# Probability rows normalised in the third slot, and first weights loaded slot by slot

**Profiler page.** One profiled execution on the slowest core, in us unless ns is written; L12 is line 12 of the kernel. 1 busy time (PEld: TensorE's weight loads), 2 busy tenths in 40 slices (PEclk: granted clock), 3 DMA queues, 4 the chain that ended last, 5 costly groups with the idle time before them and its releaser, 6 DMA issues.

```text
span 1067.4 us, 21906 instructions
## 1 busy us (share of the span) xinstructions
PE 952.6 (89%) x7672; PEld 650.8 (61%) x7676; DVE 876.0 (82%) x1972; ACT 714.4 (67%) x1462; POOL 589.8 (55%) x826
## 2 busy tenths in 40 slices
PE   4668878787668999999899989999999999999998
PEld 1223345454445666776667767676677667787776
DVE  5688899999989999998999999989999999331020
ACT  3587776796877677777776678768876687442122
POOL 1354377777798555655775556546765566422111
PEclk9888988999889999999999999999999999999999
DMA  9963589977455654785467557763666357623364
GB/s 318 325 176 69 123 232 300 279 180 173 101 159 131 155 125 107 202 183 114 96 145 172 105 107 185 194 132 86 148 146 149 86 116 143 136 77 86 90 176 135
DMA packets 252174, 164.50 MB, mean 154 GB/s; under 512 B 196000, under 2 KB 208288, under 8 KB 251552
## 3 DMA queue, kind: packets, MB, share of 16 engines
q1 hardware_dynamic: 252064, 163.10, 62.5%
HBM read 102.76 MB, written 13.11 MB: 109 GB/s over the span
## 4 chain that ended last, share of the span: by engine, by line
PE 53%; DVE 14%; ACT 10%; issue 9%; POOL 8%; DMA 5%; SPq 1%; POOLq 0%; ACTq 0%; DVEq 0%
PE ff_ps L737 42%; PE x_T_ps L691 4%; PE scores_ps L672 4%; DVE search L1097 2%; DVE top L1094 2%; DVE search L1103 2%; DVE top L1086 2%; DMA w_T<-w_T_in 2%; DMA probs_T<-prob_rows 2%; POOL g_low L1378 1%; ACT prob_rows L890 1%; ACT scores L862 1%; DMA piece<-w 1%; POOL prob_rows L1356 1%; POOL scores L1354 1%
## 5 line engine op out<-in xcount | busy, mean ns | idle before, releaser
L737 PE MATMUL ff_ps<-x_high,w_ring 128*128 128x288 f16 x1024 | 199.0, 286 | 1.5 <-ACT x_out L917 1.1
L1356 POOL TENSOR_TENSOR prob_rows<-scores,prob_rows 128x576 f16<-128x576 f32 x144 | 184.8, 1283 | 12.0
L890 ACT ACTIVATE prob_rows<-scores,inverse_total 128x576 f16<-128x576 f32 x144 | 111.0, 771 | 58.3 <-DVE inverse_total L1114 47.6
L842 ACT ACTIVATE scores<-scores_ps 128x576 f32<-128x576 f32 x144 | 92.4, 642 | 81.0 <-POOL prob_rows L1356 54.5
L737 PE MATMUL ff_ps<-x_low,w_ring 128*128 128x288 f16 x512 | 146.4, 286 | 0.0
L737 PE MATMUL ff_ps<-x_T_high,w_in_high 128*128 128x288 f16 x448 | 131.5, 294 | 15.1 <-DVE gate L1127 10.9
L672 PE MATMUL scores_ps<-keys,queries 64*64 64x288 f32 (+1 forms) x1280 | 107.0, 442 | 38.5 <-ACT scores L842 29.9
L737 PE MATMUL ff_ps<-x_T_low,w_in_high 128*128 128x288 f16 x448 | 131.2, 293 | 0.0
L737 PE MATMUL ff_ps<-x_T_high,w_in_low 128*128 128x288 f16 x448 | 131.2, 293 | 0.0
L737 PE MATMUL ff_ps<-g_high,w_out_high 128*128 128x288 f16 x448 | 128.5, 287 | 0.0
L1378 POOL TENSOR_TENSOR ab_low<-gate,ab_high 128x288 f16<-128x288 f32 x64 | 46.9, 734 | 147.2 <-ACT ab_high L957 147.1
(11 more groups left out here) (120 smaller groups left out, 2176.7 us busy)
## 6 DMA issues: line engine op xcount, KB each, us to landing
w_ring<-second_weights SPq DMA_DIRECT2D x192, 256.0 KB, 3.0
queries<-q_T SPq DMA_DIRECT2D x32, 288.0 KB, 4.4
keys<-k_T SPq DMA_DIRECT2D x8, 576.0 KB, 6.4
out<-y_out SPq DMA_DIRECT2D x32, 144.0 KB, 2.4
w_T<-w_T_in SPq DMA_DIRECT2D x2, 2048.0 KB, 17.2
v_rows<-v_rows_in SPq DMA_DIRECT2D x4, 1024.0 KB, 6.7
w_in_whole<-w_in SPq DMA_DIRECT2D x4, 1024.0 KB, 16.4
piece<-w SPq DMA_DIRECT2D x8, 512.0 KB, 5.4
```

Source lines behind the costliest of these rows:

```text
L737: last = nc.tensor.matmul(out, stationary[i], moving[j], start=first and n == 0, stop=last_one and n == 2)
L842: act.activation(sc[:, t.ring(RING), :].rearrange("p (a b) -> p a b", a=2), ps[:, :, 0:HALF], ACT.Copy).then_inc(s_copied, 1)
L890: act.activation(rows[:, rows_place(t), 0, 0:S], sc[:, t.ring(RING), :], ACT.Copy, scale=rinv[:, r:r + 1]).then_inc(prob_high, 1)
L1356: pool.tensor_tensor(rows[:, rows_place(t), 1, 0:S], row, rows[:, rows_place(t), 0, 0:S], ALU.subtract).then_inc(prob_low, 1)
```

**Timings so far.**

| | before |
|---|---|
| time, median of 3 runs | 1068.98 us (1068.22 to 1070.01) |
| profiled execution, time | 1069.15 us |
| profiled execution, span | 1067.4 us |
| TensorE (PE) busy | 952.6 us, 89% |
| VectorE (DVE) busy | 876.0 us, 82% |
| ScalarE (ACT) busy | 714.4 us, 67% |
| GpSimd (POOL) busy | 589.8 us, 55% |

**Reference program.**

```python
scores = scale * np.matmul(q, k.transpose(0, 1, 3, 2))          # (4, 8, 576, 576)
kth = np.partition(scores, -top_k, axis=-1)[..., -top_k:-top_k + 1]
scores = np.where(scores >= kth, scores, -1000000000.0)
attn = np.exp(scores - np.max(scores, axis=-1, keepdims=True))
attn = attn / (np.sum(attn, axis=-1, keepdims=True) + 1e-09)
x = np.matmul(attn, v)                                          # then (2304, 512)
h = x @ w_in                                                    # (2304, 2048)
x = (h * (1.0 / (1.0 + np.exp(-1.702 * h)))) @ w_out            # (2304, 512)
out = (((x @ w1) * (x @ w2)) @ w3) @ w_out2                     # widths 1024, 1024, 512
```

**Change tried.** Two things are changed together.

1. In the slot program: VectorE's reciprocal of a tile (`invert`) and ScalarE's high part (`high_probs`) move from the slot in which the exponential is taken to the next one. The reciprocal stands behind the first MAX8 of that slot, the high part between the next tile's mask and its exponential. The low part and the sum's bias stay on GpSimd, in the slots that they had, and so do the transposes.
2. In the first slots: v is loaded ahead of w_out2 and the first half of w3. The second half of w3, the second group of q and k, w1, w_in and w2 are issued one per slot (w_in in two slots), behind the slot's transposes, and each of these slots first waits for the search of tile s-2. The w3 product starts in slot 4 instead of 2 and ends in slot 20 as before; sums of columns, scales and the first twelve splits shift by one to two slots, the next eight by one.

```diff
@@ -91,30 +91,32 @@
 
 X2_SPREAD = CT + 1
 
-PRODUCTS_IN_SLOT = {2: 2, 3: 2, 4: 2, 5: 2, 6: 2, 7: 2, 8: 1, 9: 2, 11: 2, 12: 2, 13: 1, 14: 2, 15: 1, 16: 2, 17: 2,
-                    18: 1, 19: 2, 20: 2}
+PRODUCTS_IN_SLOT = {4: 2, 5: 2, 6: 2, 7: 2, 8: 2, 9: 1, 10: 2, 11: 2, 12: 2, 13: 1, 14: 2, 15: 2, 16: 2, 17: 2, 18: 2,
+                    19: 2, 20: 2}
 PRODUCT_SLOTS = [slot for slot, n in PRODUCTS_IN_SLOT.items() for _ in range(n)]
 assert len(PRODUCT_SLOTS) == 4 * WBLK
 
 PRODUCT_COPIES = {PRODUCT_SLOTS[4 * i + 3] + 1: i for i in range(WBLK)}
-W_IN_LOADS = {3: 0, 4: 1, 5: 2, 6: 3}
-W2_LOADS = {9: 0, 10: 1}
+W3_LOAD_SLOT, QK_LOAD_SLOT = 2, 3
+W1_LOADS = {4: 0, 5: 1}
+W_IN_LOADS = {6: (0, 1), 7: (2, 3)}
+W2_LOADS = {10: 0, 11: 1}
 
 V_LOAD_SLOT = -6
 V_SUM_SLOT = -5
 V_BOUND_SLOT = 1
 V_SPLIT_SLOTS = (3, 6)
-FIRST_V_SUM_SLOT, FIRST_V_BOUND_SLOT = 3, 5
-FIRST_V_SPLIT_SLOTS = (6, 9)
-
-MAGNITUDE_SLOTS = {7: 0, 8: 1, 10: 2, 11: 3, 12: 4, 13: 5, 14: 6, 15: 7}
+FIRST_V_SUM_SLOT, FIRST_V_BOUND_SLOT = 2, 4
+FIRST_V_SPLIT_SLOTS = (5, 10)
+
+MAGNITUDE_SLOTS = {7: 0, 9: 1, 10: 2, 12: 3, 13: 4, 14: 5, 16: 6, 17: 7}
 SUM_PEAKS = [12, 13, 4, 5, 6, 7, 14, 15]
-W_IN_SCALE_SLOT, AB_SCALE_SLOT = 16, 18
+W_IN_SCALE_SLOT, AB_SCALE_SLOT = 17, 20
 W3O_SCALE_SLOT = 25
 W_OUT_LOAD_SLOTS = {22: 0, 23: 1, 24: 2, 25: 3}
 W_OUT_SUM_SLOTS = {28: 0, 30: 1, 32: 2, 34: 3}
 W_OUT_SCALE_SLOT = 36
-SPLIT_SLOTS = {first + i: number + i for first, number, n in ((18, 0, 8), (26, 8, 4), (31, 12, 8), (40, 20, 8))
+SPLIT_SLOTS = {first + i: number + i for first, number, n in ((20, 0, 8), (28, 8, 4), (32, 12, 8), (40, 20, 8))
                for i in range(n)}
 FIRST_LOAD_SLOT = 44
 PIECES = 8
@@ -533,6 +535,24 @@
                 sp.dma_start(weight2[:, first:last, :],
                              (w1_d, w2_d)[n][first * P:last * P, :].rearrange("(k p) n -> p k n", p=P)).then_inc(w1_seen, 16)
 
+            def load_first_weights(slot):
+
+                if slot in (W3_LOAD_SLOT, QK_LOAD_SLOT, *W1_LOADS, *W_IN_LOADS, *W2_LOADS):
+                    sp.wait_ge(search_b, 3 * (slot - 1))
+                if slot == W3_LOAD_SLOT:
+                    load_w3(1)
+                if slot == QK_LOAD_SLOT:
+                    load_q(0, 1)
+                    load_k(0, 1)
+                if slot in W1_LOADS:
+                    half = W1_LOADS[slot]
+                    see_second(0, 2 * half, 2 * half + 2)
+                for k in W_IN_LOADS.get(slot, ()):
+                    load_w_in(k)
+                if slot in W2_LOADS:
+                    half = W2_LOADS[slot]
+                    see_second(1, 2 * half, 2 * half + 2)
+
             def load_w_out(part):
 
                 sp.wait_ge(product_done, WBLK)
@@ -591,14 +611,10 @@
 
                 load_q(0, 0)
                 load_k(0, 0)
+                sp.wait_ge(zeros_set, 2)
+                load_v(0)
                 sp.dma_start(wo2[:, :, :], wo2_d.rearrange("(j p) n -> p j n", p=P)).then_inc(w3_loaded[0], 16)
                 load_w3(0)
-                sp.wait_ge(zeros_set, 2)
-                load_v(0)
-                load_w3(1)
-                load_q(0, 1)
-                load_k(0, 1)
-                see_second(0, 0, KD)
 
             def step(slot):
                 if slot == 0:
@@ -606,14 +622,10 @@
                 for u in units_in(slot - 1):
                     if u.second and not (u.c == NCHUNK - 1 and u.number + 6 >= SECOND):
                         load_ahead(u)
-                if slot in W_IN_LOADS:
-                    load_w_in(W_IN_LOADS[slot])
-                if slot in W2_LOADS:
-                    half = W2_LOADS[slot]
-                    see_second(1, 2 * half, 2 * half + 2)
                 if slot in SPLIT_SLOTS:
                     load_piece(SPLIT_SLOTS[slot])
                 send_probs(Tile(slot - 3))
+                load_first_weights(slot)
                 if slot - 1 in PRODUCT_COPIES:
                     store_w3o(PRODUCT_COPIES[slot - 1])
                 if slot - 2 in SPLIT_SLOTS and SPLIT_SLOTS[slot - 2] < STORED:
@@ -1015,7 +1027,7 @@
                     act.wait_ge(w_in_loaded, 16 * KD)
                     src = w_in_whole[:, :, 512 * (i - 2):512 * (i - 1)]
                 else:
-                    act.wait_ge(w1_seen, 16 if i < 2 else 48)
+                    act.wait_ge(w1_seen, 32 if i < 2 else 64)
                     src = weight2[:, :, 512 * (i % 2):512 * (i % 2 + 1)]
                 wait(act, columns_summed, i)
                 act.activation(magnitudes[:, :, :], src, ACT.Abs).then_inc(magnitudes_set, 1)
@@ -1026,6 +1038,7 @@
                 for u in before[-1:]:
                     evacuate(u)
                 mask(Tile(slot - 2))
+                high_probs(Tile(slot - 3))
                 exponentials(Tile(slot - 2))
                 copy_scores(Tile(slot + 2))
                 for u in before[:-1]:
@@ -1035,7 +1048,6 @@
                     high_xt(ready)
                 for b, j in V_SUMS.get(slot, ()):
                     sum_v(b, j, Tile(slot - 2))
-                high_probs(Tile(slot - 2))
                 high_for = period_at(slot, X2_SPREAD + 1)
                 if high_for is not None:
                     high_x2(high_for)
@@ -1270,6 +1282,7 @@
                 if low_for is not None:
                     low_x2(low_for)
                 search(new, 0)
+                invert(Tile(slot - 3))
                 search(old, 4)
                 for u in before[1:-1]:
                     gate(u)
@@ -1291,7 +1304,6 @@
                     read_sums(MAGNITUDE_SLOTS[slot - 2])
                 for u in before[-1:]:
                     gate(u)
-                invert(Tile(slot - 2))
                 search(new, 2)
                 search(old, 6)
                 if slot - 1 in SPLIT_SLOTS:
```

**Predicted.** VectorE was taken to set the pace, with TensorE hardly freer. From 1069 us, 12 us early and 1 us in the steady part were taken off, giving 1056 us, range 1043 to 1068.

**Outcome.** Slower: a run takes 3.2% more time than it did.

The changed kernel takes 1102.15 us (median, 1100.59 to 1107.54) against 1068.6 us before: 33.6 us or 3.2% slower, ratio 1.0322 with a 95% interval of 1.0284 to 1.0359. The profiled execution took 1107.54 us with a span of 1105.7 us; it is the slowest of the four, so differences read from the two traces come out a few us larger than the 33.6 us of the medians.

The account below looks back on a forecast made before the run.

Parts of the forecast that it names:

- The early gain: First 150 us: loads spread over the slots return 7.6 us and about half of VectorE's 10.3 us idle, together 12 us.
- the stand of 7.6 us: Early, once: VectorE stood 7.6 us while ScalarE's rows waited for transposes queued behind the weight loads; forecast to be returned.
- Time won early moves everything behind it forward: Whole kernel: time won early carries through; time won later counts only where TensorE also has a gap.
- the steady part: Stretch from 500 us: VectorE and TensorE both near 95% busy, so a gain of only 1 us was given.
- ScalarE's new stand: Ahead of the copy of scores, each slot: 0.75 + 1.28 us on GpSimd, less 0.77 us exponential, about 1.25 us.
- its old ones: ScalarE's stands per slot before the change: (81.0 + 58.3) / 144 = 0.97 us, set against the new 1.25 us.
- 75% busy, which leaves room: Steady part: ScalarE busy 5 of about 6.7 us per slot, leaving room, though little, for the longer stand.
- The rival named in the prediction: Every slot: 0.3 us longer ScalarE stand delays PSUM evacuations, half reaching the end; 20 us lost, about 1077 us; slower 0.14.

**Why the prediction was wrong.**

**The main cause.** Moving the high part into the next slot put it in front of the low part of the same tile, and the copy of scores behind it may only start when that low part is done. ScalarE and GpSimd, which had worked side by side, now work one after the other there: ScalarE waits for the low part ahead of the copy in 139 of 144 tiles, where it was 61, typically 1.54 us, and stands (waits with nothing to do) 222.0 us ahead of it in all, where it was 81.0. With a sixth score buffer from tile 60 on, which lets the copy start without this low part and leaves the order of the work as the change put it, the changed kernel took 1076.8 us instead of 1102.2; the same buffer in the kernel before changed nothing (ratio 0.9992, 0.9975 to 1.0009). With the sixth buffer for tiles 20 to 37 as well the changed kernel took 1065.4 us. So the two buffers returned 36.7 us, more than the whole loss of 33.6; 25.4 of them have their control, the other 11.4 have none.

**The early gain came, and did not last.** The prediction gave 12 us in the first 150 us for loads that no longer hold up the transposes and for the stand of 7.6 us behind them. Judged by when VectorE ends the search of a tile, the changed kernel was 10.7 us ahead at tile 8, and from 43 to 51 us VectorE, which had stood there, was busy without a break. With the new loads alone the lead was 12.1 us at tile 19 (141 us). But at tile 143 7.9 us of it were left, in an execution that was the fastest of six, and by the medians 4.4 (1063.8 us against 1068.2). So the step from this gain to the end, "Time won early moves everything behind it forward", failed as well, by 4 to 8 us. The loads do not own the whole early gain either: with the slot program alone the lead at tile 8 was 5.1 us, with the high part, a slot later, standing 3.79 us for a late transpose and not 9.82.

**The step that failed: the steady part.** The prediction set ScalarE's new stand against its old ones, found room for it, and gave the steady part a gain of 1 us. The slot program alone (reciprocal and high part a slot later, loads as before) took 1111.2 us, a loss of 43. Three things were wrong in it.

- The stand was mis-sized. It was worked out as 0.75 + 1.28 us of GpSimd less 0.77 us of exponential, 1.25 us. The trace has 2.30 us between the end of the high part and the start of the copy: in the slot from 540 us three hand-overs (high part to GpSimd 0.10, between its two operations 0.08, and back 0.09) add 0.27 us, and the exponential with the reading of its sum hides only 0.76. That is 1.54 us per slot.
- It was set against the wrong thing. ScalarE's stands before, (81.0 + 58.3) / 144 = 0.97 us per slot, were taken as something that the change gives back. They were hardly on the path: in the kernel before, the sixth buffer took 35 us of the copy's wait away, ScalarE's wait for the reciprocal grew by 19 us, and the time did not change measurably. What an engine stands while it waits for the pace of others is not a price that can be credited.
- "75% busy, which leaves room" is an average. The slot was also taken too long: tiles 65 to 143 took 469.3 us before, 6.0 us each and not 6.7. A quarter of that, 1.5 us, was all the room that ScalarE had on average, and its waits already sat in it. A stand of 1.54 us fills it, and slots with more to do would overrun. The traces show that the cost is uneven: of the 78 steps from tile 65 to 143, 34 kept their time within 0.1 us, 31 lost 26.2 us between them, and 13 gave 10.7 back. That those 31 are the slots with more to do is argued, not shown. Over the whole kernel the late copy holds up TensorE (its scores waited 80.4 us for ScalarE's copy instead of 29.9) and VectorE (gates waited 46.5 us for the tanh instead of 25.4).

What the change was for did work where the copy was free. VectorE's wait for the sum fell from 42.3 to 30.0 us in all, and between 500 and 900 us from 11.8 to 1.7. With the sixth buffer in both kernels, the changed one was some 11 us faster between tiles 67 and 143. The prediction's 1 us for the steady part was thus too small for the gain and had nothing for the loss that covered it.

The rival named in the prediction, ScalarE's longer stand in every slot, was the right mechanism. It was sized at 0.3 us per slot and 20 us in all, where the stands rose by 0.69 us per slot and the slot program lost 43; all outcomes on the slower side were given 14%.

**How steep it is.** With the high part also behind the exponential the stand was 2.29 us per slot and the kernel took 1220.8 us: with the stand ahead of the exponential counted in, ScalarE stood 124 us more than in the changed kernel, and the time rose by 119 us. The slot program alone had made it stand 96 us more than before, for 43 us. So the first us of standing cost less than half a us of the kernel each, and the later ones nearly a whole one. One kernel at each end is thin ground for a law: it says only that the cost grew out of proportion here.

The Trainium skill, page "Perfetto Trace Analysis", section "Optimization Strategy", says that a gap that repeats over a stretch of the kernel can mean that there are too few buffers for the next tile. This trace agrees, with a stand of some 1.54 us in nearly every slot that one more buffer removed; but the Trainium skill speaks of the engine that should be saturated, and here the gap sat on ScalarE, busy 63% of the span.

**What stays open.** Loads alone were 15.0 us ahead at tile 23 and 7.7 at tile 43; what took that half was not found out. Nor was it separated how much of the 7.6 us that the changed kernel with both buffers still loses between tiles 19 and 43 belongs to its six tiles without the buffer.

**What to carry to other kernels.**

When an operation is moved later, follow its result to the buffer that it frees, and see which engine waits for that buffer in the same slot: here one move turned two engines that overlapped into a chain, in 139 of 144 tiles. Count every hand-over between engines into such a chain (0.08 to 0.1 us each here). Compare the new stand with the room that the engine has slot by slot (34 of 78 steps here lost nothing, 31 lost 26.2 us), not with its stands before, which may be nothing but waiting for the pace of others; and if the move is wanted all the same, give it one more buffer with it: with the buffer the moved operation paid.

**What was not expected of the hardware.**

TensorE's busy time for the same matmuls was not the same: 952.6 us before, 966.4 in the changed kernel and 987.5 with the high part behind the exponential. The granted clock of the stretch from 250 to 350 us was 0.90, 0.85 and 0.81 of full speed in the three, a mean over its two levels of 1.2 and 2.4 GHz, and TensorE was busy 75.2, 67.8 and 65.8 of these 100 us. Standing may thus cost twice, by the 14 us that the busy time rose in the changed kernel; that share was not tested by itself. Nor is a low clock in this stretch a sign of a slow kernel: in the changed kernel with both sixth buffers it was 0.81 too, with TensorE busy 70.4 us, and that kernel took 1065.4 us in all.
